# The order of five engine queues in the opening of a three-layer kernel

### What does this kernel compute?

```python
# q, k, v: (4, 8, 576, 64) float32; window 128
scores = scale * np.matmul(q, k.transpose(0, 1, 3, 2))
scores = np.where((rel >= 0) & (rel < window), scores + bias, -1e9)
attn = softmax(scores)                        # over the keys
x = (attn @ v) as (2304 tokens, 512)
# layer 1: w_in 512x1024, w_out 1024x512
h = x @ w_in
solu = h * softmax(h)
x2 = (layernorm(solu) * g_ln) @ w_out
# layer 2: w_gate, w_val 512x1536, w_out 1536x512
g = x2 @ w_gate
out = (g / (1 + np.exp(-g)) * (x2 @ w_val)) @ w_out
```

### What does the change do?

Only the functions `opening` change, with two helpers. No arithmetic is added or taken away but for one more filler matmul on TensorE (18 in place of 17). On the DMA queue the last keys of tile 3 (`load_last_k(0)`) come second, and `load_qk(4, 0)` comes ahead of piece 4. On GpSimd the two position copies and the split of the last keys move forward, and pieces 6 and 7 behind the scaling of tile 3. On ScalarE the scaling of pieces 4, 6 and 7 (`gain_part`) is queued apart from their rounding. On TensorE `first_hidden(k)`, which ran one pass over all chunks and both halves, becomes `first_part`, a call for each chunk, half and pass; and transposes of the later tiles change places.

```diff
@@ -360,32 +360,32 @@
 
             def opening():
                 load_first(0, E_MASK + 1)
+                load_last_k(0)
                 load_first(1, E_MASK)
                 sp.dma_start(const[:, :], const_d).then_inc(const_in, 16)
                 load_early(1, 0)
+                load_piece(0)
                 load_early(1, 1)
-                load_piece(0)
                 load_piece(1)
                 load_v(0, 0)
                 load_piece(2)
                 load_early(2, 0)
                 load_piece(3)
+                load_v(1, 1)
+                load_last_k(1)
+                load_qk(4, 0)
                 load_piece(4)
                 load_early(2, 1)
                 load_piece(5)
-                for g in range(2):
-                    load_last_k(g)
+                load_early(3, 0)
                 load_piece(6)
-                load_v(1, 1)
-                load_early(3, 0)
                 load_piece(7)
                 load_early(3, 1)
-                load_qk(4, 0)
                 load_v(2, 0)
                 load_qk(4, 1)
                 load_v(3, 1)
-                for g in range(2):
-                    load_qk(5, g)
+                load_qk(5, 0)
+                load_qk(5, 1)
 
             def load_x(j):
 
@@ -607,21 +607,19 @@
                 if chunks[-1] == CM - 1:
                     last.then_inc(h_ready, 1)
 
-            def first_hidden(k):
-
-                if k == 2:
-                    pe.wait_ge(x_done, 1)
+            def first_part(n, chunks, k, start, stop):
+
                 l, r = PASSES[k]
-                for c in range(CM):
+                pe.wait_ge(*((x_done, 1) if k == 2 else (x_hi, 1)))
+                for c in chunks:
                     if k == 0:
                         pe.wait_ge(win_hi, c + 1)
                     if k == 1:
                         pe.wait_ge(*win_lo(c))
-                    for n in range(2):
-                        last = mm(ps_h[:, n, :], xt[l][:, 0, c, :], win[r][:, c, n * 512:(n + 1) * 512],
-                                  start=c == 0 and k == 0, stop=c == CM - 1 and k == 2)
-                        if c == CM - 1 and k == 2:
-                            last.then_inc(h_ready, 1)
+                    last = mm(ps_h[:, n, :], xt[l][:, 0, c, :], win[r][:, c, n * 512:(n + 1) * 512],
+                              start=start and c == chunks[0], stop=stop and c == chunks[-1])
+                if stop:
+                    last.then_inc(h_ready, 1)
 
             def transpose_ln(t, h, odd):
                 pe.wait_ge(ln_ready, t + 1)
@@ -746,9 +744,11 @@
                 pe.wait_ge(warm_set, 1)
                 keep_warm(7)
                 first_scores(0)
+                keep_warm(2)
                 first_scores(1)
-                keep_warm(6)
+                keep_warm(4)
                 early_scores(1, 0)
+                keep_warm(1)
                 pe.wait_ge(const_in, 16)
                 transpose_probs(0, 0)
                 early_scores(1, 1)
@@ -757,29 +757,43 @@
                 attend(0, 0)
                 early_scores(2, 0)
                 pe.wait_ge(selected, 4)
-                pe.wait_ge(x_hi, 1)
-                first_hidden(0)
+                first_part(1, (0,), 1, True, False)
+                first_part(0, (0,), 0, True, False)
+                first_part(0, (1,), 0, False, False)
+                first_part(1, (1,), 1, False, False)
+                first_part(0, (0,), 1, False, False)
+                first_part(0, (1,), 1, False, False)
+                first_part(1, (0,), 0, False, False)
+                first_part(1, (1,), 0, False, False)
+                first_part(1, (2,), 0, False, False)
+                first_part(1, (3,), 0, False, False)
+                first_part(1, (2,), 1, False, False)
                 transpose_probs(1, 0)
-                first_hidden(1)
-                first_hidden(2)
+                first_part(0, (2,), 0, False, False)
+                first_part(0, (3,), 0, False, False)
+                first_part(0, (2,), 1, False, False)
+                first_part(0, (3,), 1, False, False)
+                first_part(1, (3,), 1, False, False)
+                first_part(0, range(CM), 2, False, True)
+                first_part(1, range(CM), 2, False, True)
                 transpose_probs(1, 1)
                 early_scores(2, 1)
                 attend(1, 1)
+                early_scores(3, 0)
                 transpose_probs(2, 0)
-                early_scores(3, 0)
                 hidden(1, 0, 1)
                 hidden(1, 1, 1)
-                transpose_ln(0, 0, 0)
                 transpose_probs(2, 1)
                 early_scores(3, 1)
+                transpose_ln(0, 0, 0)
                 attend(2, 0)
                 transpose_ln(0, 1, 0)
+                transpose_probs(3, 0)
                 hidden(2, 0, 0)
-                transpose_probs(3, 0)
+                hidden(2, 1, 0)
                 transpose_ln(1, 0, 1)
-                hidden(2, 1, 0)
+                transpose_probs(3, 1)
                 transpose_ln(1, 1, 1)
-                transpose_probs(3, 1)
 
             run(pe, step, 1, opening)
 
@@ -909,17 +923,22 @@
                 if n < CM:
                     copy(win[0][:, n, :], src).then_inc(win_hi, 1)
                     return
-                if n == CM:
-                    act_e.wait_ge(const_in, 16)
                 c = 2 * (n - CM)
                 if n in POOL_GAINS:
                     act_e.wait_ge(pool_gained, 2 * POOL_GAINS.index(n) + 2)
                 else:
-                    for i in range(2):
-                        part = src[:, i * DM:(i + 1) * DM]
-                        nc.scalar.activation(part, part, ACT.Copy, scale=gain[:, c + i:c + i + 1]).then_inc(gained, 1)
                     act_e.wait_ge(gained, 2 * ACT_GAINS.index(n) + 2)
                 copy(wout1[0][:, c:c + 2, :].rearrange("p c n -> p (c n)"), src).then_inc(wout_hi, 1)
+
+            def gain_part(n):
+
+                act_e.wait_ge(stage_in[n % STAGES], 16 * (n // STAGES + 1))
+                if n == CM:
+                    act_e.wait_ge(const_in, 16)
+                c = 2 * (n - CM)
+                for i in range(2):
+                    part = stage[:, n % STAGES, i * DM:(i + 1) * DM]
+                    nc.scalar.activation(part, part, ACT.Copy, scale=gain[:, c + i:c + i + 1]).then_inc(gained, 1)
 
             def xs_hi_part(j, slot):
 
@@ -1025,44 +1044,47 @@
                     w_hi_part(t - TILES + 3, 0)
 
             def opening():
+                split_last_k(0)
                 exp_scores(0, 0)
                 exp_scores(0, 1)
                 piece(0)
                 copy_prev(1, 0, 1)
                 piece(1)
                 copy_prev(1, 1, 1)
+                piece(2)
+                x_hi_part(0, 0)
                 exp_scores(1, 0)
-                x_hi_part(0, 0)
-                piece(2)
                 piece(3)
                 exp_scores(1, 1)
                 copy_prev(2, 0, 0)
+                gain_part(4)
                 piece(4)
                 exp_scores(2, 0)
-                split_last_k(0)
                 copy_prev(2, 1, 0)
                 exp_hidden(0, 0)
+                split_last_k(1)
+                x_hi_part(1, 1)
+                gain_part(6)
+                copy_prev(3, 0, 1)
+                exp_scores(2, 1)
                 piece(5)
-                x_hi_part(1, 1)
-                exp_scores(2, 1)
-                copy_prev(3, 0, 1)
-                split_last_k(1)
+                exp_scores(3, 0)
+                normalise(0, 0)
+                exp_hidden(1, 1)
+                copy_prev(3, 1, 1)
+                ln_hi(0, 0, 0, 0)
+                split_qk(4, 0, 0)
+                x_hi_part(2, 0)
+                ln_hi(0, 1, 0, 0)
                 piece(6)
-                normalise(0, 0)
-                split_qk(4, 0, 0)
-                exp_hidden(1, 1)
-                ln_hi(0, 0, 0, 0)
-                exp_scores(3, 0)
-                copy_prev(3, 1, 1)
-                x_hi_part(2, 0)
+                exp_scores(3, 1)
+                gain_part(7)
+                normalise(1, 1)
                 piece(7)
-                ln_hi(0, 1, 0, 0)
-                normalise(1, 1)
-                exp_scores(3, 1)
                 ln_hi(1, 0, 1, 0)
+                exp_hidden(2, 0)
                 split_qk(4, 1, 0)
                 ln_hi(1, 1, 1, 0)
-                exp_hidden(2, 0)
 
             run(act_e, step, 2, opening)
 
@@ -1352,52 +1374,52 @@
                 unfold(0, 0)
                 scale_first_probs(1)
                 select_own(1, 0, 1)
+                unfold(0, 1)
                 find_max(1, 0)
-                unfold(0, 1)
                 select_own(1, 1, 1)
                 find_max(1, 1)
+                piece(2)
+                x_lo_part(0, 0)
                 invert_sums(1, 0)
-                x_lo_part(0, 0)
-                piece(2)
```

(42 more changed lines are left out.)

### What did one profiled run look like?

One profiled execution on the slowest core, in us unless ns is written; L12 is line 12 of the kernel. 1 busy time (PEld: TensorE's weight loads), 2 busy tenths in 40 slices (PEclk: granted clock), 3 DMA queues, 4 the chain that ended last, 5 costly groups with the idle time before them and its releaser, 6 DMA issues.

```text
span 717.8 us, 12862 instructions
## 1 busy us (share of the span) xinstructions
PE 710.9 (99%) x4718; PEld 681.8 (95%) x4718; DVE 479.8 (67%) x848; ACT 410.6 (57%) x841; POOL 390.8 (54%) x400
## 2 busy tenths in 40 slices
PE   8999999999999999999999999999999999999998
PEld 7779999999999999999999999999999999999998
DVE  5987777767777777746976555655556699754650
ACT  6997777677777776664634343344433487245340
POOL 3785444544455555794838958769576937300000
PEclk9999999999999999999999999999999999999999
DMA  8834444443333323124223432414336765996822
GB/s 325 287 104 163 163 145 123 139 133 122 118 119 117 117 73 118 42 106 140 90 86 136 154 108 106 152 62 155 107 107 241 257 237 189 320 329 203 278 70 88
DMA packets 49207, 109.99 MB, mean 153 GB/s; under 512 B 3840, under 2 KB 30208, under 8 KB 49152
## 3 DMA queue, kind: packets, MB, share of 16 engines
q1 hardware_dynamic: 49152, 109.27, 44.4%
HBM read 75.04 MB, written 34.21 MB: 152 GB/s over the span
## 4 chain that ended last, share of the span: by engine, by line
PE 94%; DVE 3%; DMA 1%; ACT 1%; issue 0%; SPq 0%; POOL 0%; DVEq 0%; POOLq 0%
PE banks L662 35%; PE banks L824 18%; PE banks L648 15%; PE banks L605 13%; PE banks L593 4%; PE banks L634 2%; PE banks L578 2%; PE banks L569 2%; PE banks L570 2%; DMA w_raw<-in_wb 1%; DMA early<-in_first 1%; ACT fold L871 0%; DVE fold L1153 0%; DVE win_lo L1238 0%; SPq L442 0%
## 5 line engine op out<-in xcount | busy, mean ns | idle before, releaser
L662 PE MATMUL banks<-xs_hi,w_hi 128*128 128x384 f32 x504 | 169.6, 336 | 0.1
L662 PE MATMUL banks<-xs_hi,w_lo 128*128 128x384 f32 x504 | 169.3, 336 | 0.0
L662 PE MATMUL banks<-xs_lo,w_hi 128*128 128x384 f32 x504 | 169.1, 336 | 0.0
L662 PEld LDWEIGHTS banks<-xs_hi,w_hi 128*128 128x128 f32 x504 | 94.7, 188 | 0.9 <-ACT g_sum L842 0.4
L662 PEld LDWEIGHTS banks<-xs_lo,w_hi 128*128 128x128 f32 x504 | 94.7, 188 | 0.0
L662 PEld LDWEIGHTS banks<-xs_hi,w_lo 128*128 128x128 f32 x504 | 94.7, 188 | 0.0
L648 PE MATMUL banks<-lnt_hi,wout_hi 128*128 128x256 f32 (+1 forms) x288 | 85.5, 297 | 0.0
L824 PE MATMUL banks<-lot_hi,wo_hi 128*128 128x384 f32 x252 | 84.7, 336 | 0.0
L824 PE MATMUL banks<-lot_hi,wo_lo 128*128 128x384 f32 x252 | 84.5, 335 | 0.0
L824 PE MATMUL banks<-lot_lo,wo_hi 128*128 128x384 f32 x252 | 84.4, 335 | 0.0
L842 ACT ACTIVATE g_sum<-banks 128x384 f32<-128x384 f32 x84 | 41.1, 489 | 72.1 <-PE banks L662 56.3
(11 more groups left out here) (117 smaller groups left out, 1743.4 us busy)
## 6 DMA issues: line engine op xcount, KB each, us to landing
lot_raw<-unit_scratch SPq DMA_DIRECT2D x63, 384.0 KB, 4.7
qk_raw<-in_qk SPq DMA_DIRECT2D x28, 768.0 KB, 4.2
unit_scratch<-st_sums SPq DMA_DIRECT2D x18, 576.0 KB, 4.5
unit_scratch<-st_even SPq DMA_DIRECT2D x18, 384.0 KB, 2.5
unit_scratch<-st_odd SPq DMA_DIRECT2D x18, 384.0 KB, 3.2
w_raw<-in_wb SPq DMA_DIRECT2D x12, 512.0 KB, 4.5
v<-in_v SPq DMA_DIRECT2D x18, 256.0 KB, 2.7
x_scratch<-x_out SPq DMA_DIRECT2D x18, 256.0 KB, 2.7
```

The lines of the kernel that those rows point to most:

```text
L662: last = mm(ps[n % 2], w_of[l][:, k * P:(k + 1) * P], x_of[r][:, k * HALF:(k + 1) * HALF], start=start and k == 0 and i == 0, stop=k == 1 ...
```

### What were the times without the change?

| what | value |
|---|---|
| median of 3 runs | 719.5 us (719.3 to 721.59) |
| the profiled execution, its own time | 719.61 us |
| its span in the profile | 717.8 us |
| PE busy | 710.9 us (99%) |
| DVE busy | 479.8 us (67%) |
| ACT busy | 410.6 us (57%) |
| POOL busy | 390.8 us (54%) |
| chain that ended last | PE 94%, DVE 3%, DMA 1%, ACT 1% |

### What was expected?

TensorE was taken to bind the kernel from the first regular step on, the change acting only in the opening; 0.57 + 0.9, about 1.5 us saved, gave 718.0 us, between 716.4 and 719.9 us.

### Faster or slower?

Run time stayed within half a per cent, up by 0.28%.

The changed kernel takes 721.9 us (721.32 to 723.51, 11 runs) against 719.88 us for the kernel before in the same runs: a ratio of 1.0028 (1.002 to 1.0036), 2.0 us slower. The forecast was 718.0 us, 1.5 us faster.

A forecast was written before the change was run, and what follows sets the result against it.

The forecast's parts named there:

- TensorE binds behind the opening: From the first regular step on TensorE binds; an earlier start of tile 4's scores, now 50.33 us, should reach the end whole.
- the extra loads in front cost nothing: At the start of the opening: extra loads cost nothing if the early tiles still land before use.
- the way to a slower kernel: Opening: tile 3's keys delay the first softmax, about 1 us, piece before transposition copy 1.07 us; 721.7 us; slower chance 0.11.
- two short waits, 0.57 us: TensorE's opening waits for the low part of `w_in`, 0.17 us, and the unfolding of tile 1, 0.40 us, would go.
- about 0.9 us would be won ahead of tile 2's product: ScalarE rounds one piece less, 1.07 us; tile 3's first probabilities' transpose fills TensorE's 1.08 us hole; about 0.9 us gained.
- up to 1.07 us could come back at the transposition bank: Near the opening's end: piece 7, rounded ahead of the bank's copy, could bring back a wait of up to 1.07 us.

### Why was the prediction wrong?

The main cause of the 2.0 us is idle time of TensorE in the opening, at three places that the forecast's sum held at nothing: the wait for the second input load, behind a load of 256 KB put second in the DMA queue (2.03 us in the trace); the wait for tile 1's first probabilities, in the middle of tile 0's product (1.75 us); and the wait for the one transposition bank near the end (1.07 us). With start and middle mended (the load third, the splits of its keys later, and VectorE's sums for those probabilities ahead of a piece of the weights), the changed kernel was 0.9 us slower than before (720.93 against 720.04 us), so 1.1 of the 2.0 us hang on those two. With the end's late transposes put alone into the kernel before (tile 1's first layer-norm transposes behind both halves of tile 2's product), that became 0.9 us slower too (720.97 against 720.04 us). The intervals are 0.1 to 1.4 and 0 to 1.3 us. That both are 0.9 us is in part chance: in the changed kernel the late transposes are set off by a wait of 0.64 to 0.67 us that the change did take away ahead of tile 2's product, and with start and middle mended, about 0.6 us are still lost there.

- **That TensorE binds behind the opening, so that a shift of tile 4's scores reaches the end whole: right.** From those scores to the end both kernels took 667.5 us.
- **That the extra loads in front cost nothing: wrong, and the first step that failed.** The condition named was that the early tiles land before use. The second half of tile 0 didn't: TensorE waited 2.03 us for it, and its scores began at 8.24 in place of 6.05 us. With this load alone moved, the kernel before became 1.9 us slower (721.92 against 720.04 us). Part of that is TensorE's clock, which fell in six of those eleven executions: of the four at full clock three took 720.36 to 720.98 us, 0.3 to 0.9 us more than before. The changed kernel kept its full clock in nine of eleven executions, so the 1.9 us can't be carried over to it. Another 256 KB in the same place, in rows of 2 KB in place of 512 bytes, cost 2.25 us, so the size of the pieces is not the cause.
- **That the way to a slower kernel is a held-up first softmax, about 1 us, and the piece ahead of the transposition copy, 1.07 us, 721.7 us in all: near the measured 721.9 us, but partly by luck.** The load was the right one. It didn't hold up the first softmax, whose first exponentials began at 7.42 us against 7.62 us before, but that of the second group, at 11.84 in place of 9.41 us. The middle, which this way left out, cost too, and the piece wasn't what delayed the copy.
- **That two short waits, 0.57 us, would go: the waits went, the gain didn't.** In their place TensorE waited 1.75 us for tile 1's first probabilities. Their sums stood on VectorE behind piece 2, which took 2.48 in place of about 1.2 us as GpSimd was splitting its own pieces then, and GpSimd's scaling took 1.93 in place of 1.04 us beside VectorE's piece 3. With the sums ahead of piece 2 and the transposes one part earlier the wait fell to 0.51 us and the kernel was 1.4 us slower than before, in place of 2.0 us. Behind the rest of the wait stands ScalarE, by that trace: its exponentials for these sums are queued behind piece 2 and the rounding of tile 0's input, and VectorE waited 0.99 us for them. That order was undone in no run.
- **That about 0.9 us would be won ahead of tile 2's product: right in kind, 0.67 us in size.** The wait there shrank from 1.08 to 0.41 us. From tile 3's second scores to tile 2's product it took 46.12 - 40.46 = 5.66 us, against 42.98 - 37.52 = 5.46 us before, but with two more groups of transposes in between, 0.87 us of work that the kernel before does elsewhere. ScalarE has the split of tile 4's keys, 1.48 us, ahead of tile 2's input; whether the 0.41 us left are due to it is not shown.
- **That up to 1.07 us could come back at the transposition bank: it came, 1.07 us, but for another reason, and it was left out of the sum.** The prediction blamed the last piece of the weights, rounded ahead of the copy. That piece ended at 52.24 us, and the transposes to be copied themselves only at about 51.70 + 0.60 = 52.30 us: they stand behind both halves of tile 2's product, with one group of transposes to hide the copy and the subtraction. The kernel before with only this move had no piece in the way, ScalarE idle for 1.78 us, and was 0.9 us slower.
- **The mends don't add up one by one.** With the load alone put third the changed kernel was still 1.8 us slower than before, and with the keys of tile 3 taken out of the start 1.7 us slower; the middle alone mended left 1.4 us. With the load third, ScalarE's and GpSimd's splits of those keys later, and the middle mended, 0.9 us were left. An early start ran into the wait in the middle: with the load third, tile 0's attention was 1.1 us earlier than with the middle mended (15.31 and 16.41 us), and tile 3's second scores were level (38.47 and 38.48 us).

How GpSimd and VectorE held each other up can be read closely: GpSimd's two pieces ended at 15.87 + 4.70 = 20.57 us, and VectorE's piece 2, queued at 19.16 us, ended at 21.64 us, 1.07 us later, near the 1.19 us of a piece undisturbed; GpSimd's scaling ended at 24.54 us, 0.90 us after VectorE's piece 3 (23.64 us), near its 1.04 us alone. The Trainium skill's page "SBUF — State Buffer", section "SBUF: two separate sides", says that the port pair of the two is an exclusive lock, which a VectorE operation with two inputs in SBUF also takes against a GpSimd one that reads SBUF, and that the later of them fully blocks; by that rule the trace agrees, as each took about its lone time after the other's end.

What stays open: how much of the 1.1 us is the start's and how much the middle's, as the two hide each other; what ScalarE's order in the middle costs by itself; and why some executions wait 0.8 to 1.1 us for the load of a later tile's scores where others of the same load order don't. The traces show 1.1 and 1.2 us where the medians show 0.9 us; the profiled execution of the kernel before was itself 0.4 us faster than its median (719.61 against 720.04 us), and both distances are within the intervals.

### What carries over to other kernels?

In an opening that is one chain from the first load to the first product, nothing that is needed later should stand ahead of a load on that chain: 256 KB more in front cost 1.9 us in the median, with the fall of TensorE's clock behind the wait. When two engines hand one buffer back and forth, count the work that the waiting engine has left between the two uses; moving a large product ahead of the first use leaves nothing to hide the second behind. And to judge a reordering, add up all idle time of the binding engine up to one fixed point, here 3.59 us before and 6.32 us after: one wait that gets shorter says nothing of the others, and a distance between two milestones misleads when the reordering has moved work into it or out of it.

### What did the runs show of the hardware that was not expected?

TensorE's clock fell after the new wait in some executions and not in others. These are stretches of the changed kernel's trace (busy us of each engine, then clock, DMA share, GB/s):

```profile
core 0: us, PE busy (x) PEld busy (x) DVE busy (x) ACT busy (x) POOL busy (x), PEclk, DMA share, GB/s
4.00:8.00 4.00, 2.21 (x14) 1.84 (x13) 1.42 (x3) 1.18 (x4) 0.68 (x1) 1.00 0.96 326
8.00:12.00 4.00, 3.76 (x18) 3.74 (x19) 1.59 (x5) 1.46 (x9) 2.66 (x3) 0.57 1.03 417
12.00:13.00 1.00, 1.00 (x6) 0.90 (x5) 0.79 (x2) 0.97 (x6) 0.00 (x0) 1.00 1.01 401
```

and of the kernel with the middle mended, whose start is the same:

```profile
8.00:12.00 4.00, 3.46 (x23) 3.11 (x24) 2.31 (x7) 2.70 (x13) 3.17 (x3) 1.00 1.02 416
```

After an idle time of 2.03 us the granted clock from 8 to 12 us was 0.57, so most of it at the lower of the two levels, 1.2 GHz; after one of 1.48 us it stayed at 2.4 GHz. The eight matmuls of the second group then took 1.98 in place of 1.16 us, and tile 0's attention began 17.30 - 8.24 = 9.06 us after them in place of 16.41 - 8.33 = 8.08 us. The Trainium skill's page "TensorE: Matmul & The Clock Gate", Part 1, says that the throttled state is the default and activity releases it; the trace agrees so far as the clock fell behind the idle time and was back by 12 us. The length of this idle time goes by when a load lands, and the clock differed between executions of one kernel: of the eleven with only that load moved, six had a mean clock of 0.998, one 0.999 and four 1.000.
